# A chain of attention and two feed-forward layers on one core: other transfers, another memory place and another order in the last stage

**Trace summary.** One profiled execution on the slowest core, in us unless ns is written; L12 is line 12 of the kernel. 1 busy time (PEld: TensorE's weight loads), 2 busy tenths in 40 slices (PEclk: granted clock), 3 DMA queues, 4 the chain that ended last, 5 costly groups with the idle time before them and its releaser, 6 DMA issues.

```text
span 906.6 us, 17998 instructions
## 1 busy us (share of the span) xinstructions
PE 874.6 (96%) x7448; PEld 852.8 (94%) x7448; DVE 572.0 (63%) x799; ACT 465.0 (51%) x732; POOL 252.2 (28%) x172
## 2 busy tenths in 40 slices
PE   6998999999999999999999988999999989999998
PEld 5887999999999999999999988999999768999998
DVE  3697866477954653532242487765657679887884
ACT  2565654445654555412132357877778655333431
POOL 0335764446764664000041321422122000000000
PEclk9998999999999999999999999999999999999999
DMA  9994133333337336334623134242435494344442
GB/s 257 248 262 109 48 99 99 100 99 99 101 100 237 100 103 224 113 111 149 217 68 132 53 131 151 106 152 105 152 135 191 141 260 123 116 131 127 127 130 70
DMA packets 125425, 124.10 MB, mean 137 GB/s; under 512 B 7616, under 2 KB 97856, under 8 KB 125344
## 3 DMA queue, kind: packets, MB, share of 16 engines
q1 hardware_dynamic: 125344, 122.95, 43.8%
HBM read 80.45 MB, written 42.47 MB: 136 GB/s over the span
## 4 chain that ended last, share of the span: by engine, by line
PE 81%; DVE 6%; DMA 4%; ACT 3%; SPq 2%; issue 2%; POOL 1%; DVEq 0%; ACTq 0%
PE pair L721 14%; PE pair L723 14%; PE pair L722 14%; PE pair L819 6%; PE pair L821 6%; PE pair L820 6%; PE pair L882 5%; PE pair L884 5%; PE pair L883 5%; DMA a_kt<-ktok 1%; PE pair L635 1%; PE pair L665 1%; PE pair L671 1%; DVE cb L1489 1%; PE pair L650 1%
## 5 line engine op out<-in xcount | busy, mean ns | idle before, releaser
L721 PE MATMUL pair<-xc,wc 128*128 128x288 f32 x672 | 199.4, 297 | 0.5 <-ACT cp L1008 0.2
L722 PE MATMUL pair<-xc,wc 128*128 128x288 f32 x672 | 198.2, 295 | 0.0
L723 PE MATMUL pair<-xc,wc 128*128 128x288 f32 x672 | 197.6, 294 | 0.0
L1008 ACT ACTIVATE cp<-pair 128x576 f32<-128x576 f32 x160 | 103.5, 647 | 156.2 <-PE pair L723 150.2
L1668 POOL TENSOR_TENSOR wc<-wt,wc 128x512 fp32r<-128x512 f32 x84 | 122.8, 1485 | 92.1 <-ACT wc L941 86.5
L721 PE MATMUL pair<-xc,wr 128*128 128x288 f32 x448 | 133.6, 298 | 6.8 <-ACT cp L1008 6.3
L722 PE MATMUL pair<-xc,wr 128*128 128x288 f32 x448 | 132.2, 295 | 0.0
L723 PE MATMUL pair<-xc,wr 128*128 128x288 f32 x448 | 131.8, 294 | 0.0
L721 PEld LDWEIGHTS pair<-xc,wc 128*128 128x128 f32 x672 | 125.9, 187 | 1.4 <-issue 1.3
L723 PEld LDWEIGHTS pair<-xc,wc 128*128 128x128 f32 x672 | 126.6, 188 | 0.0
L722 PEld LDWEIGHTS pair<-xc,wc 128*128 128x128 f32 x672 | 126.2, 188 | 0.0
(11 more groups left out here) (124 smaller groups left out, 1711.9 us busy)
## 6 DMA issues: line engine op xcount, KB each, us to landing
b_scratch<-cb SPq DMA_DIRECT2D x32, 576.0 KB, 2.9
bt<-b_scratch SPq DMA_DIRECT2D x112, 128.0 KB, 2.6
a_scratch<-cb SPq DMA_DIRECT2D x24, 576.0 KB, 2.9
av_r<-a_scratch SPq DMA_DIRECT2D x8, 1728.0 KB, 8.4
wt<-wB SPq DMA_DIRECT2D x72, 128.0 KB, 2.9
a_k<-kT SPq DMA_DIRECT2D x16, 288.0 KB, 7.3
a_q<-qT SPq DMA_DIRECT2D x16, 288.0 KB, 6.0
a_v<-vtok SPq DMA_DIRECT2D x16, 288.0 KB, 7.1
```

The costliest lines, as they stand in the source:

```text
L721: pe.matmul(o, wh, xh, start=FIRST[i] and j == 0, stop=False, skip_group_check=True)
L722: pe.matmul(o, wh, xl, start=False, stop=False, skip_group_check=True)
L723: mm = pe.matmul(o, wl, xh, start=False, stop=j == 1, skip_group_check=True)
L1008: act.activation(copied(g, n)[:, :, :], pair[(X, Q, X, X)[n]][:, :, 0:HALF], ACT.Copy).then_inc(s_c, 1)
```

**Old kernel.**

- three runs, median: 907.89 us (907.78 to 915.53)
- profiled execution: 908.38 us, span 906.6 us
- TensorE matmuls busy: 874.6 us (96%)
- VectorE, ScalarE, GpSimd busy: 572.0, 465.0, 252.2 us
- last step of the stage before: matmuls up to 709.5 us
- plain quarters: 709.62 to 761.4 us
- Strassen quarters: from 761.4 us to the end
- matmuls begun from 800 to 850 us: 419, TensorE busy 50.00 us, VectorE 42.02 us, granted clock 1.00
- granted clock, 730 to 740 and 740 to 750 us: 0.87 and 0.96

**Computes.**

```python
# batch 4, heads 8, sequence 576, head_dim 64, all float32
scores = (q @ k^T) / sqrt(64)
x = (scores * causal_decay_per_head) @ v          # 2304 tokens x 512
xn = x / rms(x) * rms_g
x = (silu(xn @ w_gate) * (xn @ w_val)) @ w_out    # inner width 1536
h = x @ w_in                                      # 2304 x 512 @ 512 x 2048
g = where(h >= 1, h, where(h <= -1, 0, (h + 1)**2 / 4))
out = g @ moe2_w_out                              # 2304 x 2048 @ 2048 x 512
```

**Change tried.**

- The blocks of tokens of a plain quarter lie in `bp` as kk, feature block, 256 tokens, and one transfer brings them (before: four of 128 tokens). The blocks of a Strassen quarter lie in `bt` and `bl` as feature block, block, 128 tokens (before: block, feature block, tokens), and come in three transfers (before: four). The reads and writes of VectorE, ScalarE and TensorE follow that.
- The A21 block of the third group of weights lies at `z_raw + 512`, that of the fourth at `z_cl`. The third group (`wq(2)`) is loaded at the start of the last step (before: after the last step's results were stored).
- `load_b(1)` and `load_b(2)` are issued before the two stores of step GALL - 2 (before: after them), `load_b(4)` before the wait for the end of all steps, and then the order is 5, 8, 6, 9, 7 (before: 5, 8, 9, 6, 7).
- The lists of ScalarE and VectorE after the last step are reordered. The same operations are done.

```diff
--- before.py
+++ after.py
@@ -170,21 +170,21 @@
 
 
 
-        wq_at = (z_xc, z_xc + XC + 512, z_xc2, z_copy2 + 2 * 15360)
-        wa21_at = (z_w + 8 * 4096, z_w + 9 * 4096, z_cl, z_raw)
+        wq_at = (z_xc, z_xc + XC + 512, z_xc2, z_copy2 + 2 * 15360 + 512)
+        wa21_at = (z_w + 8 * 4096, z_w + 9 * 4096, z_raw + 512, z_cl)
         wqt = [place(f"wqt{r}", [7, 2, 2, WIDE], wq_at[r]) for r in range(NGRP)]
         wa21t = [place(f"wa21t{r}", [2, 2, WIDE], wa21_at[r]) for r in range(NGRP)]
         apart = [(wa21_at[r] - wq_at[r]) // 1024 for r in range(NGRP)]
         wq = [place(f"wq{r}", [apart[r] + 4, WIDE], wq_at[r], F32R) for r in range(NGRP)]
 
         bp_at = (z_w + 6 * 4096, z_w, z_w + 2 * 4096)
-        bp = [place(f"bp{i}", [2, 4, 2, P], bp_at[i], F32R) for i in range(3)]
-        bpt = [place(f"bpt{i}", [2, 4, 2, P], bp_at[i]) for i in range(3)]
+        bp = [place(f"bp{i}", [2, 2, 2, 2 * P], bp_at[i], F32R) for i in range(3)]
+        bpt = [place(f"bpt{i}", [2, 2, 2, 2 * P], bp_at[i]) for i in range(3)]
 
         bq_at = (z_copy2, z_copy2 + 15360, z_w + 6 * 4096, z_w)
         bh = [place(f"bh{i}", [7, 2, P], bq_at[i], F32R) for i in range(4)]
-        bl = [place(f"bl{i}", [8, 2, P], bq_at[i] + 7168, F32R) for i in range(4)]
-        bt = [place(f"bt{i}", [8, 2, P], bq_at[i] + 7168) for i in range(4)]
+        bl = [place(f"bl{i}", [2, 8, P], bq_at[i] + 7168, F32R) for i in range(4)]
+        bt = [place(f"bt{i}", [2, 8, P], bq_at[i] + 7168) for i in range(4)]
         oo = [place(f"oo{i}", [2, DM], z_w + 4 * 4096 + i * 4096) for i in range(2)]
         c1, u2, u3, uw = (place(n, [WIDE], z_raw + i * 1024) for i, n in enumerate(("c1", "u2", "u3", "uw")))
 
@@ -376,11 +376,11 @@
 
         def odds(t):
 
-            return t[:, 2:8, :, :].rearrange("p (i two) c t -> p i two (c t)", two=2)[:, :, 1, :]
+            return t[:, :, 2:8, :].rearrange("p c (i two) t -> p c i two t", two=2)[:, :, :, 1, :]
 
         def evens(t):
 
-            return t[:, 0:8, :, :].rearrange("p (i two) c t -> p i two (c t)", two=2)[:, :, 0, :]
+            return t[:, :, 0:8, :].rearrange("p c (i two) t -> p c i two t", two=2)[:, :, :, 0, :]
 
         def load_at(un):
 
@@ -522,15 +522,17 @@
                 last = GALL - NT + ((T + 1) * 2 * P - 1) // SEQ
                 for g in (last - 1, last):
                     sp.wait_ge(d_as[g % 2], stored(g))
-                for kk in range(2):
-                    for th in range(2):
-                        f, t = FC // 2 * kk + 2 * r, (2 * T + th) * P
-                        if k < NQP:
-                            dst, d = bpt[k % 3][:, 1, 2 * kk + th, :, :], d_bp[k % 3]
-                        else:
-                            at = ((LOW[B11], LOW_B12), (LOW[B21], LOW[B22]))[kk][th]
-                            dst, d = bt[k % 4][:, at, :, :], d_bl[k % 4]
-                        sp.dma_start(dst, b_s[:, f:f + 2, t:t + P]).then_inc(d, 16)
+                t = 2 * T * P
+                b = b_s[:, :, t:t + 2 * P].rearrange("p (kk f) t -> p kk f t", kk=2)[:, :, 2 * r:2 * r + 2, :]
+                if k < NQP:
+                    sp.dma_start(bpt[k % 3][:, 1, :, :, :], b).then_inc(d_bp[k % 3], 16)
+                    return
+
+                i = k % 4
+                sp.dma_start(bt[i][:, :, LOW[B11]:LOW_B12 + 1, :].rearrange("p c h t -> p c (h t)"),
+                             b[:, 0, :, :]).then_inc(d_bl[i], 16)
+                sp.dma_start(bt[i][:, :, LOW[B21], :], b[:, 1, :, 0:P]).then_inc(d_bl[i], 16)
+                sp.dma_start(bt[i][:, :, LOW[B22], :], b[:, 1, :, P:2 * P]).then_inc(d_bl[i], 16)
 
             for g in range(GB, GALL):
                 n = g - GB
@@ -556,31 +558,35 @@
                     load_unit(un)
                 if n == GC - 2:
                     load_b(0)
-                if n in (GC - 3, GC - 2):
+                if n >= GC - 3:
 
                     sp.wait_ge(s_p, 7 * g)
+                    if n == GC - 1:
+
+                        sp.wait_ge(s_wl, 7 * UALL)
                     load_wq(n - (GC - 3))
+                if n == GC - 1:
+
+                    sp.wait_ge(s_p, 7 * g + 3)
+                    load_b(1)
                 if n:
                     store_b(g - 1, 0)
+                if n == GC - 1:
+                    sp.wait_ge(s_p, 7 * g + 5)
+                    load_b(2)
+                if n:
                     store_b(g - 1, 1)
-
-            sp.wait_ge(s_p, 7 * (GALL - 1) + 3)
-            load_b(1)
-            sp.wait_ge(s_p, 7 * (GALL - 1) + 5)
-            load_b(2)
             store_b(GALL - 1, 0)
             sp.wait_ge(s_q, 2)
             load_b(3)
             store_b(GALL - 1, 1)
+            sp.wait_ge(s_q, 4)
+            load_b(4)
 
             sp.wait_ge(s_p, 7 * GALL)
             sp.wait_ge(s_a, GB + 4 * GC)
-            sp.wait_ge(s_wl, 7 * UALL)
-            load_wq(2)
-            sp.wait_ge(s_q, 4)
-            load_b(4)
             load_wq(3)
-            for k in (5, 8, 9, 6, 7):
+            for k in (5, 8, 6, 9, 7):
                 if k < NQP:
                     sp.wait_ge(s_q, 2 * (k - 2))
                 else:
@@ -847,7 +853,7 @@
                             else:
                                 pe.wait_ge(s_wAd, 4 * (r - 1) + 2 * (kk + 1))
                         for c in range(2):
-                            xh, xl = b[:, 0, 2 * kk + th, c, :], b[:, 1, 2 * kk + th, c, :]
+                            xh, xl = (b[:, low, kk, c, th * P:(th + 1) * P] for low in range(2))
                             first, last = r == kk == c == 0, r == NGRP - 1 and kk == c == 1
                             pe.matmul(o, xh, w_wide(r, kk, 0, c), start=first, stop=False)
                             pe.matmul(o, xh, w_wide(r, kk, 1, c), start=False, stop=False)
@@ -876,7 +882,7 @@
                             pe.wait_ge(s_od, 7 * (T - 2 - NPLAIN) + (1, 4, 6, 7)[n // 2])
                     o = out_bank(T, i)
                     for c in range(2):
-                        xh, xl = bh[b][:, HIGH[i], c, :], bl[b][:, LOW[i], c, :]
+                        xh, xl = bh[b][:, HIGH[i], c, :], bl[b][:, c, LOW[i], :]
                         first, last = r == 0 and c == 0, r == NGRP - 1 and c == 1
                         wh, wl = w[:, 4 * i + c, :], w[:, 4 * i + 2 + c, :]
                         pe.matmul(o, xh, wh, start=first and n % 2 == 0, stop=False, skip_group_check=True)
@@ -1138,16 +1144,16 @@
                     act.activation(wq[r][:, 4 * i:4 * i + 2, :], w_last(r, i), ACT.Copy).then_inc(s_wSh, 1)
 
             def plain_b_hi(k):
-                act.wait_ge(d_bp[k % 3], 64 * (k // 3 + 1))
+                act.wait_ge(d_bp[k % 3], 16 * (k // 3 + 1))
                 act.activation(bp[k % 3][:, 0, :, :, :], bpt[k % 3][:, 1, :, :, :], ACT.Copy).then_inc(s_ph, 1)
 
             def b_hi(k):
                 i, n = k % 4, 3 * (k - NQP)
                 act.wait_ge(s_bT, n + 2)
-                act.activation(bh[i][:, 0:3, :, :].rearrange("p i c t -> p i (c t)"), odds(bt[i]),
+                act.activation(bh[i][:, 0:3, :, :].rearrange("p i c t -> p c i t"), odds(bt[i]),
                                ACT.Copy).then_inc(s_bh, 1)
                 act.wait_ge(s_bT, n + 3)
-                act.activation(bh[i][:, 3:7, :, :].rearrange("p i c t -> p i (c t)"), evens(bt[i]),
+                act.activation(bh[i][:, 3:7, :, :].rearrange("p i c t -> p c i t"), evens(bt[i]),
                                ACT.Copy).then_inc(s_bh, 1)
 
             for g in range(GB, GALL):
@@ -1213,33 +1219,34 @@
                     act.wait_ge(s_od, 7 * (n - 1) + 6)
                 act.activation(c1[:, :], out_bank(T, 0), ACT.Copy).then_inc(s_oe, 1)
 
+            plain_b_hi(1)
             parabola(GALL - 1, 0)
-            plain_b_hi(1)
+            plain_b_hi(2)
             parabola(GALL - 1, 1)
-            plain_b_hi(2)
+            plain_w_hi(2, range(4))
             parabola(GALL - 1, 2)
             parabola(GALL - 1, 3)
             plain_b_hi(3)
-            plain_w_hi(2, range(4))
+            sum_w_hi(0)
             plain_b_hi(4)
-            sum_w_hi(0)
             plain_b_hi(5)
             plain_w_hi(3, range(4))
             plain_b_hi(6)
+            plain_b_hi(7)
+            b_hi(8)
             sum_w_hi(1)
-            plain_b_hi(7)
+            plain_out(0)
+            b_hi(9)
+            plain_out(1)
             sum_w_hi(2)
-            b_hi(8)
-            b_hi(9)
-            plain_out(0)
-            plain_out(1)
-            sum_w_hi(3)
             T = NPLAIN
             for k in range(10, NQ):
                 if k == last_quarter(T) + 3:
                     first_product(T)
                     T += 1
                 b_hi(k)
+                if k == 10:
+                    sum_w_hi(3)
             first_product(T)
 
 
@@ -1529,28 +1536,30 @@
 
             def b_sums(k):
                 i, n = k % 4, 3 * (k - NQP)
```

(34 more changed lines are left out.)

**Predicted.** The prediction took TensorE to bound the kernel before and after, with only its gaps to win: 907.9 - 5.9 (gaps) - 1.5 (slow clock) + 0.8 (possible new gap) = 901.3 us, range 899.7 to 904.3.

**Outcome.** The edit saved 0.69% of the run time.

| | before | after |
|---|---|---|
| median of 11 runs each | 910.46 us | 905.44 us |
| ratio of the times | 1 | 0.9931, 95% interval 0.9905 to 0.9957 |
| profiled execution, its span | 908.38, 906.6 us | 900.61, 898.8 us |
| last stage (first plain matmul to the end of the span) | 906.6 - 709.62 = 196.98 us | 898.8 - 707.87 = 190.93 us |
| TensorE idle in it | 2.15 + 0.77 + 3.00 + 0.91 = 6.83 us | 0.43 + 1.06 + 0.67 = 2.16 us |

The change makes the kernel 0.7% faster, 6.3 us of 910.5. (The ratio is that of the means, 904.42 and 910.71 us; the medians are 5.0 us apart.) The time of the kernel before given ahead of the prediction was 907.89 us; the ratio makes 901.6 us of it. Of the two profiled executions, 6.05 us of the difference of 7.8 us are in the last stage.

A forecast was written before the change was run, and what follows sets the result against it.

The forecast's parts named there:

- the longest gap: Last stage, plain quarters: TensorE idles 3.00 us until the third group of weights lands; loading it in the last step removes this.
- Three gaps of the plain quarters: Last stage: TensorE's idle stretches of 2.15, 0.77 and 3.00 us among the plain quarters go, 5.9 us in all.
- 1.5 us at the slow clock: After the 3.00 us gap about seven matmuls are 0.43 us apart instead of 0.23 us; this 1.5 us goes.
- Two blocks of VectorE work: Low parts of summed weights, 2.49 us each, behind the last plain quarter's copy: 0.9 us gap stays, about 0.8 us may follow.
- The gap at quarter 3: Last stage: 0.77 us wait for quarter 3's tokens, loaded behind the last step's first store, closes as that store moves up.
- Fewer transfers: Fewer, longer transfers relieve the queue but bring nothing in the Strassen quarters, where no load holds TensorE up.
- The way to end slower, costlier strides: Strassen quarters: finer strides make VectorE's five operations half as long again, some 935 us; slower by over 1% had chance 0.03.

**Why the prediction was right.**

The prediction said 901.3 us on 907.9, within 1%. The measured ratio is 0.9931, which is 901.6 us on 907.9. That the two agree to 0.3 us is luck in part: the interval of the ratio runs from 899.3 to 904.0 us. The terms are the better test. The main cause is that TensorE no longer waits in the first quarters of the last stage for transfers that SyncE's queue issued late. Its idle time in that stage fell from 6.83 to 2.16 us (4.67 us; 5.1 us forecast), and the matmuls at half clock behind the longest gap are gone, which with everything else that is not idle time makes 1.38 us (1.5 us forecast). Together 6.05 us; the last stage went from 196.98 to 190.93 us.

- **Three gaps of the plain quarters, 5.9 us, were to go.** All but 0.43 us went. The largest single part is the third group of weights, loaded in the last step. With that alone on the kernel before, the stage took 193.33 us, 3.65 us less.
- **1.5 us at the slow clock were to go with the longest gap.** Right: matmuls of 512 columns were 0.43 us apart after the gap of 3.00 us, and 0.23 us otherwise; the first seven distances behind the gap sum to 2.99 us, 1.3 us more than the same seven behind the gap of 0.77 us. Over all traces, the stage less TensorE's idle time was 188.2 to 189.0 us where no idle stretch exceeded 1.97 us, and 190.2 to 191.6 us in the others, each of which had slow matmuls behind a stretch of 2.29 us or more (3.00 us in the kernel before).
- **Two blocks of VectorE work behind the copy of the last plain result were to keep a gap of 0.9 us and add one of 0.8 us.** They are 1.06 and 0.67 us. With the blocks made earlier, in VectorE's own idle time, both went and the stage took 189.74 us.
- **The gap at quarter 3 was to close "just enough", because the last step's first store moves up with ScalarE's and VectorE's lists.** It closed, but the lists did not move the store. It was issued 11.5 us after the first plain matmul in the kernel before and 8.5 us after it in the kernel after, and likewise 8.5 us with the new order of the queue alone and with the old lists on the kernel after. The lists closed only the last 0.34 us of the gap, and won nothing in the sum: with the old ones the stage took 190.75 us against 190.93.
- **Left out: a gap of 0.43 us stays at quarter 4.** Load 4 stood behind the last store, whose data comes late. With that load ahead of the store the gap was gone (190.19 us).
- **Fewer transfers were to bring nothing in the Strassen quarters.** True there: with four transfers again the gaps in them are 0.91 and 0.67 us, none longer than in the kernel after. In the plain quarters the fewer transfers bring something: with four again the stage took 192.09 us, 1.16 us more. But with the merged transfers as the only change on the kernel before it took 197.57 us, 0.6 us more than that kernel.
- **The way to end slower, costlier strides, did not happen.** VectorE's operations have the same mean durations, 1218, 951 and 690 ns. The 935 us given for it do not follow from the numbers beside them: 3.7 us made half as long again is 5.55 us, 0.55 us over TensorE's 5.0 us, and 28 such quarters are 15 us. An excess of over 1 us each needs all of VectorE's work, 42.02 us of each 50, or 4.2 us for a quarter.

What the prediction did not see is that the parts depend on each other. The new order of the queue alone changed nothing (197.16 us): the 2.7 us of idle time that it took away came back as a longer wait for the third group, 5.24 instead of 3.00 us, and as slow matmuls behind it. The order and the merged transfers together, without the early weights, made the stage 2.5 us longer (199.49 us). There load 4 went as one transfer just ahead of the third group and the fourth group straight behind it, and the group took 10.9 us from first issue to landing instead of 6.9 us; with nothing behind it still took 8.5 us. With the early weights in place the same order and transfers won 2.58 us (from 193.33 to 190.75 us, all with the old lists), so on top of them the early weights were worth 8.74 us, and not the 3.65 us that they bring alone. Taking the early loads 1 and 2 out of the kernel after cost 5.56 us. Summing up gaps gave nearly the right total only because the change removed the last to arrive along with the others.

**What to carry to other kernels.**

In a list of gaps in front of one engine, those upstream are worth nothing while a later transfer still comes at its own time; first move the transfer that arrives last, and only then the others. A load queued behind a store waits for that store's data too, so issue loads that are free to go ahead of stores that are not, and look at what is issued just ahead of and straight behind a large transfer that is needed now: here it made 1 MB take from 6.4 to 10.9 us. Work that has to be done before a fixed point belongs in the idle time of its engine and not behind a wait for the engine that it feeds. Weight sums made earlier and load 4 ahead of the last store together took 2.5 us more off the last stage, and the kernel to 0.9893 of the one before.

**What the runs showed of the hardware.**

- **The same 1 MB took from 6.4 to 10.9 us to land, by its neighbours on the queue.** In four transfers, with a store and one load of 512 KB just ahead, it took 8.5 us from first issue to landing with nothing behind it and 10.9 us with another 1 MB straight behind. With the load ahead as four transfers of 128 KB it took 6.4 us, although 1 MB stood straight behind it there too. The extra time of the 10.9 us was in the last of the four transfers (8.43 against 6.04 us), and three transfers issued after that one landed before it. Each figure is of one trace.
- **One transfer of 512 KB landed no sooner than four of 128 KB** when a store was just ahead: at 715.7 us after its start at 709.60 us, against 715.0 us for the four, begun from 709.39 to 711.65 us. The next load differed too (one transfer at 711.42 us, or pieces from 712.16 us).
- **The clock has two levels.** After idling for 2.29, 2.42, 2.63, 3.00, 5.00, 5.24 and 6.71 us TensorE started at matmuls 0.43 us apart, after 2.15 us and less at 0.23 us. After 3.94 us, in one run, the first five distances were 0.22 to 0.31 us and the next eight 0.37 to 0.43 us. For 512 columns these are 1.2 and 2.4 GHz; the granted clock was 0.50 from 738 to 740 us in the kernel before, behind the gap of 3.00 us, and 1.00 from 730 to 750 us in the kernel after. The Trainium skill ("TensorE: Matmul & The Clock Gate", Part 1) gives the same two levels, with the columns divided by the clock as the distance between starts when cold (0.427 us for 512); the 0.43 us here agree.
- **The spread of the total comes from ahead of the last stage.** From trace to trace it began anywhere from 707.87 to 713.71 us, though nothing ahead of the last steps differs between the kernels. In the 14 traces of this case TensorE began 1589 to 1619 matmuls in the first 100 us, at a mean granted clock of 0.95 to 0.98; and from 300 to 400 us the traces are of two kinds. The windows of that stretch in the kernel after, and then in the run with the transfers alone:

```profile
300.00:400.00 100.00, 98.09 (x737) 97.89 (x736) 48.38 (x56) 48.07 (x72) 32.31 (x26) 1.00 0.41 136
```

```profile
300.00:400.00 100.00, 98.09 (x725) 97.89 (x724) 48.38 (x56) 47.48 (x71) 32.77 (x26) 0.98 0.41 136
```

Twelve matmuls fewer in 100 us, at 0.98 of the clock, are 12 x 100 / 737 = 1.6 us. Six of the traces were of the first kind, eight of the second. Why the clock drops there in some executions of the same work was not tried. The last stage moves less: its rest stayed within 0.8 us over the seven traces without slow matmuls, so it shows effects of about 1 us in single traces.
